# Attention scores from a high and a low half stacked to full height, and a rounding moved from ScalarE to GpSimd

### Which function is being tuned?

```python
def _attn_ref(q, k, v):
    B, H, S, D = q.shape                      # 4, 8, 576, 64
    block = 64
    scores = (1.0 / np.sqrt(D)) * np.matmul(q, k.transpose(0, 1, 3, 2))
    pos = np.arange(S)
    mask = pos[:, None] // block >= pos[None, :] // block
    scores = np.where(mask, scores, -1000000000.0)
    scores = scores - np.max(scores, axis=-1, keepdims=True)
    attn = np.exp(scores)
    attn = attn / (np.sum(attn, axis=-1, keepdims=True) + 1e-09)
    return np.matmul(attn, v)

def _moe_ref(x, domain_probs, w1, w2):        # x 2304 x 512, w1 4 x 512 x 1024
    p = domain_probs / (domain_probs.sum(-1, keepdims=True) + 1e-09)
    out = np.zeros((N, D))
    for e in range(E):
        out += p[:, e:e + 1] * (np.maximum(x @ w1[e], 0.0) @ w2[e])
    return out
```

### Which lines change?

For pairs 2 to 15, twelve DMAs per pair copy the parts of q and k within SBUF, so that a head's 64 rows stand twice above each other: `q_both` is q_hi above q_lo, `k_twice` k_hi above k_hi, `q_mask` q_hi above rows of ones and zeros, `k_mask` k_lo above the masked value. Two products over 128 rows then give the scores of one head, mask included, in place of three products over 64 rows and one for the mask. The last chunk takes its two heads one after the other: eight multiplies in place of six. The masks are made by GpSimd at the start and put in place by eight DMAs. q and k get a third slot and are loaded and split earlier; the first expert weights, whose place the new tiles share, are loaded in iteration 15 (before: 13). Besides, GpSimd rounds x to `x_hi` for pairs 0 to 12, which ScalarE did.

```diff
@@ -136,13 +137,42 @@
         u4, top = place("u4", [P, 2, HD], F32, top)
         above = top
 
-        top = shared
-        qk_hi, qk_lo, qk_raw = [None] * 2, [None] * 2, [None] * 2
-        v_split, v_raw = [None] * 2, [None] * 2
-        for r in range(2):
+
+
+
+        STACKED = 2
+        QK_SLOTS = 3
+        qk_hi, qk_lo, qk_raw = [None] * QK_SLOTS, [None] * QK_SLOTS, [None] * QK_SLOTS
+        q_both, q_mask, k_twice, k_mask = [None] * 2, [None] * 2, [None] * 2, [None] * 2
+
+        def place_qk(r, top):
             qk_hi[r], top = place(f"qk_hi{r}", [P, QK], F32R, top)
             qk_raw[r], _ = place(f"qk_raw{r}", [P, QK], F32, top)
             qk_lo[r], top = place(f"qk_lo{r}", [P, QK], F32R, top)
+            return top
+
+        def place_q(r, top):
+            q_both[r], top = place(f"q_both{r}", [P, 2, QW], F32R, top)
+            q_mask[r], top = place(f"q_mask{r}", [P, 2, QW], F32R, top)
+            return top
+
+
+        top = place_q(0, weights)
+        for t in (k_twice, k_mask):
+            name = "k_twice" if t is k_twice else "k_mask"
+            k, top = place(name, [P, 2, S], F32R, top)
+            t[0] = [k[:, h, :] for h in range(2)]
+        top = place_qk(2, top)
+        assert top <= shared - 4 * E * UNIT
+
+        for t, x in ((k_twice, x_lo), (k_mask, x_hi)):
+            ends = [(p % PER_BATCH) * N + (p // PER_BATCH) * S for p in (PAIRS - 1, PAIRS - 2)]
+            t[1] = [x[:, at:at + S] for at in ends]
...
+        STACKS = 12
+
+        def stacks(p):
+
+            return stacked[p % 2], 16 * STACKS * ((p - STACKED) // 2 + 1)
...
             def load_qk(p):
 
-                wait(sp, scores_ready, CHUNKS * (p - 1))
-                sp.dma_start(qk_raw[p % 2][:, :], qk[p]).then_inc(qk_loaded[p % 2], 16)
+                if p >= STACKED + QK_SLOTS:
+                    sp.wait_ge(*stacks(p - QK_SLOTS))
+                else:
+                    wait(sp, scores_ready, CHUNKS * (p - QK_SLOTS + 1))
+                sp.dma_start(qk_raw[p % QK_SLOTS][:, :], qk[p]).then_inc(qk_loaded[p % QK_SLOTS], 16)
+
+            def place_masks():
+                sp.wait_ge(masks_made, 2)
+                for r in range(2):
+                    for h in range(2):
+                        sp.dma_start(q_mask[r][D:P, h, :].bitcast(F32),
+                                     x_sum[0:D].rearrange("p a b -> p (a b)")[:, 0:QW]).then_inc(masks_placed, 16)
+                        sp.dma_start(k_mask[r][h][D:P].bitcast(F32), x_moved[0:D, :]).then_inc(masks_placed, 16)
+
+            def stack(p):
+                r, c = p % 2, p % QK_SLOTS
+                sp.wait_ge(qk_ready, 2 * p)
+
+                if p >= STACKED + 2:
+                    sp.wait_ge(scores_ready, CHUNKS * (p - 1))
+                for h in range(2):
+                    head = slice(h * D, (h + 1) * D)
+                    for dst, src in ((q_both[r][0:D, h, :], qk_hi[c][head, 0:QW]), (k_twice[r][h][0:D], qk_hi[c][head, QW:QK]),
+                                     (k_twice[r][h][D:P], qk_hi[c][head, QW:QK]), (q_both[r][D:P, h, :], qk_lo[c][head, 0:QW]),
+                                     (q_mask[r][0:D, h, :], qk_hi[c][head, 0:QW]), (k_mask[r][h][0:D], qk_lo[c][head, QW:QK])):
+                        sp.dma_start(dst.bitcast(F32), src.bitcast(F32)).then_inc(stacked[r], 16)
...
@@ -443,13 +508,21 @@
             sp.dma_start(gate_raw[:, :, :], gates).then_inc(gate_spread, 16)
             load_qk(1)
             load_v(0)
+            load_qk(2)
             load_v(1)
-            load_qk(2)
-            for p in range(2, PAIRS):
+            place_masks()
+            for p in range(1, PAIRS):
                 if p + 1 < PAIRS:
-                    load_qk(p + 1)
-                load_v(p)
-                if p == PAIRS - 3:
+                    stack(p + 1)
+
+                for n in (3,) if p == 1 else (4, 5) if p == 2 else (p + 3,):
+                    if n < PAIRS:
+                        load_qk(n)
+                if p > 1:
+                    load_v(p)
+                if p == PAIRS - 1:
+
+                    sp.wait_ge(scores_ready, CHUNKS * (PAIRS - 1))
                     load_w1(0)
                     load_w1(1)
                     load_w2(0)
...
+            def make_masks():
+
+                ones = x_sum[0:D].rearrange("p a b -> p (a b)")
+                nc.gpsimd.memset(ones[:, 0:QW], 0.0).then_inc(masks_cleared, 1)
+                nc.gpsimd.memset(x_moved[0:D, :], 0.0).then_inc(masks_cleared, 1)
+                ones = ones[:, 0:FULL * P].rearrange("p (c w) -> p c w", w=P)[:, :, 0:BLOCK]
+                masked = x_moved[0:D, 0:FULL * P].rearrange("p (c w) -> p c w", w=P)[:, :, BLOCK:P]
+                for n, (at, value) in enumerate(((ones, 1.0), (masked, MASKED))):
+                    pool.wait_ge(masks_cleared, n + 1)
+                    nc.gpsimd.affine_select(out=at, in_=at, compare_op=ALU.not_equal, fill=value, base=0,
+                                            pattern=[[-1, FULL], [0, BLOCK]], channel_multiplier=1).then_inc(masks_made, 1)
...
+            def x_hi_of(p):
+                pool.wait_ge(x_scaled, p + 1)
+                nc.gpsimd.tensor_scalar(x_hi[:, x_cols(p)], x_sum[:, p % 2, :], 1.0, 1.0, ALU.mult,
+                                        ALU.mult).then_inc(x_hi_out, 1)
...
@@ -582,15 +673,22 @@
                     widen_inverse(t - 1)
                 if t > 0:
                     scale_tail(t - 1)
+                if 2 < t < PAIRS:
+                    x_hi_of(t - 3)
                 if t > 2:
                     x_lo_of(t - 3)
                 if t == PAIRS:
                     widen_inverse(t - 1)
                     first_w2_sums()
-                if t + 1 < PAIRS:
-                    split_qk(t + 1)
+                if t == 0:
+                    split_qk(1)
+                elif t > STACKED and t + 2 < PAIRS:
+                    split_qk(t + 2)
                 if t < PAIRS:
                     split_v(t)
+                if t <= STACKED:
+
+                    split_qk(t + 2)
                 if t == PAIRS - 1:
                     split_first_w1()
...
@@ -699,8 +800,6 @@
                     exp(t, 1, (0,))
                 if before:
                     transposed_hi(t - 1, 3, 1)
-                if t > 2 and now:
-                    x_hi_of(t - 3)
                 if now:
                     exp(t, 1, (1,))
...
@@ -1060,11 +1162,31 @@
                 r = p % 2
                 if p == 0 and c in (0, CUT // P):
                     pe.wait_ge(qk_first_lo, 2 if c == 0 else 4)
+                elif c == 0 and p < STACKED:
+                    pe.wait_ge(qk_ready, 2 * p)
                 elif c == 0:
-                    pe.wait_ge(qk_ready, 2 * p)
+                    pe.wait_ge(*stacks(p))
+                    if p == STACKED:
+                        pe.wait_ge(masks_placed, 16 * 8)
 
                 wait(pe, exp_done, exps(p, c - 2) if c >= 2 else exps(p - 1, c + FULL - 1))
                 b = slot_bank(p, c)
+                if p >= STACKED:
+                    rows = slice(c * P, (c + 1) * P)
+                    halves = ((q_both[r], k_twice[r]), (q_mask[r], k_mask[r]))
+                    for h in range(2):
+                        for n, (x, y) in enumerate(halves):
+                            if c < FULL:
+                                last = nc.tensor.matmul(banks[:, b + h, 0:(c + 1) * P], x[:, h, rows], y[h][:, 0:(c + 1) * P],
+                                                        start=n == 0, stop=n == 1)
+                                continue
+
+                            for i in range(2):
+                                last = nc.tensor.matmul(banks[:, b + i, 0:HALF], x[:, h, rows],
+                                                        y[h][:, i * HALF:(i + 1) * HALF],
+                                                        start=h == 0 and n == 0, stop=h == 1 and n == 1)
+                    last.then_inc(scores_ready, 1)
+                    return
```

More of the change, by code:

```diff
@@ L118, in place_h @@
             return top
+        weights = top
         for r in range(2):
@@ L145, in block_attention_moe @@
             qk_lo[r], top = place(f"qk_lo{r}", [P, QK], F32R, top)
+            return top
[13 more added lines that the diff above has]
+            t[1] = [x[:, at:at + S] for at in ends]
+        top = shared
+        v_split, v_raw = [None] * 2, [None] * 2
+        for r in range(2):
+            top = place_qk(r, top)
         assert top >= first_hidden
@@ L162, in block_attention_moe @@
         pT_lo, top = place("pT_lo", [P, 2, PT], F32R, top)
+        top = place_q(1, top)
         top = max(top, above)
@@ L195, in block_attention_moe @@
         first_loaded = [sem(f"first_loaded{n}") for n in range(4)]
-        qk_loaded = [sem(f"qk_loaded{r}") for r in range(2)]
+        qk_loaded = [sem(f"qk_loaded{r}") for r in range(QK_SLOTS)]
+        stacked = [sem(f"stacked{r}") for r in range(2)]
```

(12 more changed lines are left out.)

### Where does the old version spend its time?

How to read it: one execution, slowest core, us unless ns; L and a number is a source line. 1 busy time by engine, 2 the same in 40 slices (tenths; PEclk the granted TensorE clock), 3 DMA queues, 4 the chain that set the end, 5 groups by cost and what they waited for, 6 DMA issues and landing times.

```text
span 964.4 us, 16462 instructions
## 1 busy us (share of the span) xinstructions
PE 952.8 (99%) x6306; PEld 850.6 (88%) x6306; DVE 753.9 (78%) x1284; ACT 503.7 (52%) x937; POOL 169.5 (18%) x225
## 2 busy tenths in 40 slices
PE   8999999999999999999999999999999999999998
PEld 7888888888999899998999999899998999999997
DVE  6999999999999998666667866666786766677765
ACT  7999999954454444434434433343443334344543
POOL 7799988810000000000000000000000000000000
PEclk9999999999999999999999999999999999999999
DMA  3342334047566557876656676665667666565752
GB/s 108 87 136 86 85 89 148 15 145 249 179 198 225 184 196 249 251 226 207 217 182 202 205 255 224 207 216 176 202 210 237 224 208 209 180 205 186 238 193 92
DMA packets 71582, 176.79 MB, mean 183 GB/s; under 512 B 27088, under 2 KB 28624, under 8 KB 71504
## 3 DMA queue, kind: packets, MB, share of 16 engines
q1 hardware_dynamic: 71504, 175.73, 56.5%
HBM read 154.18 MB, written 21.53 MB: 182 GB/s over the span
## 4 chain that ended last, share of the span: by engine, by line
PE 92%; ACT 3%; DVE 2%; issue 2%; DVEq 0%
PE banks L1138 41%; PE banks L1282 33%; PE banks L1098 5%; PE banks L1243 5%; PE banks L1119 4%; PE banks L1077 3%; ACT probs L611 2%; ACT x_moved L622 1%; DVE x_sum L799 1%; DVE pT_lo L790 1%; PE banks L1130 1%; PE banks L1158 0%; PE banks L1083 0%; DVE neg_max L765 0%; DVE total L933 0%
## 5 line engine op out<-in xcount | busy, mean ns | idle before, releaser
L664 ACT CAST h_hi<-h_sum 128x512 fp32r<-128x512 f32 (+2 forms) x224 | 145.9, 652 | 366.2 <-DVE h_sum L873 232.2
L1282 PE MATMUL banks<-w_hi,h_hi 128*128 128x256 f32 x896 | 253.6, 283 | 0.0
L1282 PE MATMUL banks<-w_lo,h_hi 128*128 128x256 f32 x896 | 253.5, 283 | 0.0
L1282 PE MATMUL banks<-w_hi,h_lo 128*128 128x256 f32 x896 | 253.0, 282 | 0.0
L1138 PE MATMUL banks<-x_lo,w_hi 128*128 128x512 f32 (+1 forms) x640 | 237.5, 371 | 0.1
L1138 PE MATMUL banks<-x_hi,w_lo 128*128 128x512 f32 (+1 forms) x640 | 236.9, 370 | 0.0
L1138 PE MATMUL banks<-x_hi,w_hi 128*128 128x512 f32 (+1 forms) x640 | 235.4, 368 | 0.0
L873 DVE SCALAR_TENSOR_TENSOR h_sum<-banks,gate 128x512 f32<-128x512 f32 (+1 forms) x160 | 101.9, 637 | 135.2 <-PE banks L1138 135.1
L1282 PEld LDWEIGHTS banks<-w_hi,h_lo 128*128 128x128 f32 x896 | 171.5, 191 | 5.3 <-DVE w_lo L849 0.2
L1282 PEld LDWEIGHTS banks<-w_lo,h_hi 128*128 128x128 f32 x896 | 171.5, 191 | 4.9
L1282 PEld LDWEIGHTS banks<-w_hi,h_hi 128*128 128x128 f32 x896 | 171.5, 191 | 0.0
(11 more groups left out here) (104 smaller groups left out, 1229.4 us busy)
## 6 DMA issues: line engine op xcount, KB each, us to landing
w_raw<-w SPq DMA_DIRECT2D x131, 512.0 KB, 3.7
w_hi<-sums_d SPq DMA_DIRECT2D x48, 512.0 KB, 5.7
w_lo<-sums_d SPq DMA_DIRECT2D x48, 512.0 KB, 6.5
w_late<-w SPq DMA_DIRECT2D x29, 512.0 KB, 4.3
qk_raw<-qk SPq DMA_DIRECT2D x15, 608.0 KB, 3.8
sums_d<-w_hi SPq DMA_DIRECT2D x16, 512.0 KB, 5.6
sums_d<-w_lo SPq DMA_DIRECT2D x16, 512.0 KB, 6.7
v_raw<-v SPq DMA_DIRECT2D x32, 160.0 KB, 2.9
```

Of the source, the lines that this page charges most:

```text
L664: nc.scalar.copy(h_hi[r][:, first:end, 0:half], h_sum[r][:, first:end, 0:half]).then_inc(h_hi_done, 1)
L1282: last = nc.tensor.matmul(banks[:, P_BANK[p], words], x[r][:, a, tokens], y[r][:, w, :], start=i == 0 and t == 0 and m == 0, stop=i == STA ...
```

### How fast was the old version?

| what | value |
| --- | --- |
| median of three runs | 968.05 us (966.36 to 969.96) |
| the profiled execution, its span | 966.23 us, 964.4 us |
| one attention iteration (from one copy of GpSimd at line 551 at 110.05 us to the next at 121.76 us) | 11.7 us |
| busy between 100 and 140 us: TensorE, VectorE, ScalarE, GpSimd | 39.04, 37.09, 37.42, 36.17 us |
| DMA share and rate between 100 and 140 us | 0.26, 73 GB/s |
| load of q and k of a pair | 608 KB, 3.8 us from issue to landing |
| load of v of a pair | two of 160 KB, 2.9 us each |
| granted TensorE clock | 1.00 of full speed in every stretch |

### What was predicted before the run?

TensorE's own sequence was taken to set the pace of attention, a chain through ScalarE and VectorE close behind. 968 - 4 (multiplies) - 1 (ScalarE's relief) + 1.5 (masks) = 964.5 us, range 957 to 976.

### Faster or slower?

The kernel now needs 4.3% more time.

The kernel after takes 1008.68 us (median of 4 runs, 1007.01 to 1014.29) against 967.30 us before (median of 4 runs): the ratio is 1.0433, 95% interval 1.0387 to 1.048, or 41 us more. The profiled execution took 1007.9 us, its span 1006.1 us. I had predicted 964.5 us and a range of 957 to 976.

What follows compares the result with a forecast made beforehand.

Steps and rivals of the forecast that it cites:

- TensorE's sequence sets the pace of attention: Sixteen attention iterations of 11.72 us: TensorE, busy 39.04 of 40 us, sets the pace, a ScalarE and VectorE chain close behind.
- The multiplies get 0.3 us an iteration cheaper: TensorE's scores: chunk 3 from 1.01 to 0.93 us, chunks 0 to 2 some 0.4 less, last chunk 0.87 to 1.05.
- the 4 us over fourteen pairs: Attention on TensorE: the net saving of about 0.3 us an iteration, taken over fourteen pairs.
- GpSimd has just enough room for the rounding: GpSimd per iteration: takes over 0.67 us of rounding, keeps 0.3 to 0.4 us spare, just enough for a shorter iteration.
- ScalarE's relief: ScalarE loses the rounding of x to GpSimd; counted as 1 us gained for the kernel.
- Copies land in 8 us, v in 11 to 12 us: Twelve copies per pair, some 1.9 MB: 8 us, with v queued behind landing after 11 to 12; an iteration just holds that.
- The strongest way to the other side: Copies and v take 14 us, GpSimd stalls, iteration 12.6 us, kernel near 979 us; slower by over 0.5% given 0.23.
- The start costs 1.5 us: Kernel start: masks cost GpSimd 1 to 2 us, entered in the sum as 1.5 us.

### Why was the prediction wrong?

**The main cause.** The change feeds TensorE through twelve copies within SBUF per pair, and SyncE issues them in one list with the loads of q, k and v. The issue of a copy takes about 0.64 us with the gap to the next (0.60 us in the rows, for 32 KB and for 160 KB alike), twelve take 7.7 us; the list first waits for GpSimd's split of q and k, and only behind the copies come the loads that GpSimd needs next. In iterations 1 to 3 GpSimd stood still for 8.2, 13.7 and 8.0 us for such loads, and in most later ones for 0.5 to 2.9 us. With v's load moved ahead of the copies, and nothing else but the place of the loads of q and k changed, the kernel took 992.0 us instead of 1008.7. With the copies cut to 128 columns as well it took 979.8 us, and from the fifth iteration on one took 11.72 us on average, as in the kernel before. So, with the edits in this order, 16.7 of the 41 us lost are the loads' place behind the wait and the issues, and 12.2 the bytes of the later pairs' copies, for which TensorE waits once the loads are out of the way (one copy landed 10.5 us after its issue, the DMA engines being full and loads of the gates among the copies). The split depends on that order: with the copies cut to 128 columns but v's load still behind them the kernel took 1000.9 us, so the bytes alone bring 7.8 us and the loads' place, changed after them, 21.1. That issues count by themselves is shown by the kernel after with only six of the twelve copies from pair 4 on: it moved more bytes than the one with twelve short copies and took 989.2 us.

The last 12.8 us are lost by the third iteration and were not taken apart by a run. In the trace of the kernel with v's load ahead and short copies 5.7 of them are there when the first stacked scores start. Two chains end there within 0.1 us of each other: the copies of the first pair, twelve issues and their landing behind GpSimd's split (21.18 to 31.42 us), and TensorE's own work, held up 2.6 us by work on the probabilities that GpSimd now does behind that split; so neither alone accounts for it. The others come in the iteration in which pair 3 is still copied in full; TensorE waits 6.3 us there for a copy.

**TensorE's sequence sets the pace of attention: right, as far as the runs show it.** Whenever the supply was there, an iteration took 11.7 us, in the kernel before and in both stacked ones that reached it, and in the kernel before, moving 0.67 us an iteration from ScalarE to GpSimd changed nothing (967.9 us). That VectorE does not hold the pace was not tried.

**The multiplies get 0.3 us an iteration cheaper: wrong, they gain nothing.** For chunk 3, the scores over 512 keys, I took the rate of 320-column multiplies, 0.146 us apart, and got 0.93 us for four of 512 columns. They took 1.02 us, the old form 1.01. The rate held for three of them (0.23 to 0.24 us, as worked out); the first took 0.32, and the sum had no term for that. From the timelines of the kernel before and of the one with v's load ahead of the copies, each time from a chunk's first start to the next operation: chunks 0 and 1 together 1.10 and 0.98 us, chunk 2 0.84 and 0.79, chunk 3 1.01 and 1.01 where nothing disturbs it, chunk 4 0.87 and 1.15. That is 3.82 us before and 3.93 after: chunks 0 to 2 give back 0.17 us in place of the 0.4 forecast, and the last costs 0.28 more in place of 0.18. Two halves already ran side by side, as TensorE's timeline of the kernel before has them:

```profile
101.73 0.48 PE L1077 MATMUL banks<-qk_hi,qk_lo 64*128 64x512 f32 x2
102.05 0.40 PE L1077 MATMUL banks<-qk_hi 64*128 64x512 f32 x2
102.37 0.67 PE L1098 MATMUL banks<-ident,probs 128*128 128x128 f32 x2
```

A couple of 512-column halves, one for each head, takes 0.32 us from start to start, two full-height multiplies 0.46 us, so three couples (0.96) cost about as much as four whole ones (0.92), and the last chunk, with eight multiplies for six, lost outright. The Trainium skill, page "TensorEngine Tiling (Array Packing)", section "Key Properties", says that different tiles can load weights and multiply in parallel; the 0.32 us of a couple against 0.46 us agree. The iteration is 11.73 us with the new form, once only six copies are made, and 11.72 us with the old form: of the 4 us over fourteen pairs nothing came. Where the 0.1 us goes by which the new form is dearer is open.

**GpSimd has just enough room for the rounding: right.** In the kernel before, with the rounding alone moved, the time was 967.9 us, ratio 1.0013. The 1 us for ScalarE's relief, which I counted as a gain, did not come there.

**Copies land in 8 us, v in 11 to 12 us: the term that was mis-sized.** I worked from the bytes of one load and gave the issues no time of their own. Nor do the 8 us follow from the rate named: 608 KB in 3.8 us makes 11.4 us of the twelve copies (six of 160 KB and six of 144), and 8 only if part of the 3.8 us is taken off as latency, which I did not say. With all loads ahead of the copies, twelve of them took 12.4 us from the first issue to the last landing (94.73 to 107.18 us). v landed 14.4 us after the split: 9.3 us until its issue, which follows twelve copies and a load, and 5.1 us of transfer. The strongest way to the other side that I named, 14 us and an iteration of 12.6, was what came in the later iterations (14.4 and 12.71 us), and its 11 us are about the 10 that were lost behind iteration 5. But I gave slower only 0.23, and the other 31 us were in no term.

**The start costs 1.5 us: wrong by 30 us.** I priced only the masks there, and on GpSimd they cost nothing: it made them between 1.71 and 3.6 us, while it would have waited for the gates, whose sum began at 5.96 us (6.28 before). Most of it is the order of SyncE's list: with v's load moved ahead of the copies the kernel was 11.3 us behind at iteration 5 instead of 31.4. Why it costs so much more than later on is argued from the traces and not tried. In steady work a late load should cost about half its lateness, for the chain from one split of q and k over v to the split of two pairs on (103.38 to 129.15 us, lines 608) has two iterations to run through; at the start each link waits for the one before it: q and k of pair 3 behind the copies of pair 2, the split of pair 3 behind them, the copies of pair 3 behind that split, v of pair 2 behind those copies. I had read the order of the list in the diff and had not walked it through for the first three pairs.

### What carries over to other kernels?

Count the issues of an in-order DMA list as work of their own (here 0.64 us each, for 32 KB as for 160 KB), and look at what stands behind them: a load that needs nothing of a batch of dependent copies belongs ahead of the batch, and a wait for copies to land does not belong right behind their issue. Walk a changed order through the first iterations, where nothing is buffered yet; there this change lost three quarters of what it cost. Before halves are stacked to fill the contraction, read from start to start what a couple of halves costs beside one full multiply; a third fewer products is no gain when couples overlap.

### What did the runs show of the hardware that I had not expected?

A copy's issue did not depend on the bytes (0.60 us for 32 KB and for 160 KB), while landing did. A few issues took longer, up to 4.40 us (at 84.20 us in the kernel with v's load ahead of the copies, where the DMA share is 1.07 to 1.10); why was not tried. The DMA view from 100 to 200 us, of the kernel after (count, size, median us from issue to landing),

```profile
q_mask<-qk_hi SPq DMA_DIRECT2D x15, 160.0 KB, 2.9
```

and of the kernel after with copies of 128 columns:

```profile
q_mask<-qk_hi SPq DMA_DIRECT2D x16, 32.0 KB, 1.9
```

The Trainium skill, page "DMA: Bandwidth & Descriptors", section "Issuing engines are not separate DMA queues", quotes that the time on the sequencer to initiate a DMA "is usually small relative to the DMA itself". Here it is a fifth to a third of the time to landing, and issues add up where transfers overlap: the measurement decides.

A stall of TensorE costs more than its length. In the kernel with v's load ahead of the copies it stood still for 7.96 us, until 91.73 us; from there to 97 us it was granted 0.50 of its clock, the 1.2 GHz level of 1.2 and 2.4 GHz, and the eight multiplies of two chunks took 2.08 us there against 0.92 us at the full clock (at 117.52 us of the same trace). At work again, it was granted 0.66 from 97 to 99 us and 1.00 from 99 us on. In the kernel after the granted clock is 0.88 between 20 and 60 us and 0.83 between 60 and 100 us, and 1.00 in every stretch of the kernel before. The Trainium skill, page "TensorE: Matmul & The Clock Gate", Part 1, names the same two levels and has activity release the throttle; the trace agrees, with 0.50 after the stall and 1.00 again at work.
